# Routing of the expert layer in two parts, the first inside the last dense block

## The diff under test

The first 18 chunks are routed inside the last dense block: the logits of the block before come one to two strips earlier or later than they did, and between the strips VectorE chooses the experts, takes the ranks, finds the expert with the most tokens, places its first 512 tokens in four tiles, and writes their indices and gates. That expert's weights are loaded in four halves through one staging buffer and split in strips 10, 12, 14 and 16, over the part of the dense weights that is done with. TensorE gets the rank and slot matmuls of the 18 chunks in strips 5 and 13 and the transpose of the first gathered rows in the last one. After the block the first expert's four tiles run at once, in straight code; the copy, transpose, logits and routing of the other six chunks are placed between their parts, and the tables of all remaining tiles are built there. The loop over tiles starts at tile 4. The experts are then visited in turn from the first one, always all eight, and the second expert's weights are loaded after the late gates. Buffers and PSUM banks are laid out anew for it. All parts of the computation stay. Lines that are only "..." are left out.

```diff
@@ -44,9 +44,12 @@
 GF = F // P
 GE = FE // P
 NCH = NTOK // P
-NT = (NTOK + E * (P - 1)) // P
-NT0 = NTOK // P
+EC = 18
+TA = 4
+NT = (NTOK - EC * P // E + E * (P - 1)) // P + TA
+NT0 = (NTOK - TA * P) // P + TA
 TT = 32
...
+EXP_AT, RANK_AT, SLOTS_AT = 3, 5, 13
+FIRST_AT = [10, 12, 14, 16]
+LAST_LOGITS = {3: (0, 1), 4: (2,), 5: (3, 4), 6: (5,), 7: (6, 7), 8: (8,), 9: (9, 10), 10: (11,)}
...
+            def first_weights():
+
+                sp.wait_ge(s_visits, 1)
+                e0 = expert(0)
+                for n in range(4):
+                    if n:
+                        sp.wait_ge((s_w1, s_w2)[(n - 1) // 2], (n - 1) % 2 + 1)
+                    sp.dma_start(stage, weight_half(n // 2, n % 2, e0)).then_inc(s_r0, 16)
+
+            def load_weights(r, which, e):
+
+                raw_w, loaded, split = ((raw1, s_r1, s_w1), (raw2, s_r2, s_w2))[which]
+                for p in range(2):
+                    sp.wait_ge(split, 2 * (r - 1) + p + 1)
+                    sp.dma_start(raw_w[:, p * HALF // 2:(p + 1) * HALF // 2], weight_half(which, p, e)
...
                     store(2 * i + half - 1)
                 if attend:
                     load_chunk(b, c0 + 2)
+                else:
+                    first_weights()
...
-            for r in range(2, E):
-                if r + 1 < E:
-                    with sp.If(nvisit > r + 1):
-                        load_weights(r + 1, 0, expert(r + 1))
-                with sp.If(nvisit > r):
-                    load_weights(r, 1, expert(r))
+            for r in range(1, E):
+                e = expert(r)
+                load_weights(r, 0, e)
+                load_weights(r, 1, e)
...
+            stored(EC // SUB)
+            gather(0, 0)
+            gather(1, 1)
+            pool.wait_ge(s_idx, 1)
+            pool.wait_ge(s_tx, 1)
+            gather(2, 0)
+            tile(0, 0)
+            pool.wait_ge(s_tx, 3)
+            pool.wait_ge(s_src, 2)
+            stored(NBLK)
+            gather(4, 0)
+            slot_gates()
+            scatter(1, 1)
+            tile(2, 0)
+            tile(3, 1)
+            pool.wait_ge(s_idx, 2)
+            pool.wait_ge(s_tabs, 1)
+
             n_tiles = pool.value_load(ntile_i[0:1, 0:1], min_val=NT0, max_val=NT)
...
+            def first_high(n):
+
+                act.wait_ge(s_r0, 16 * (n + 1))
+                act.wait_ge(s_h, GF * (NBLK - 1) + 4 * (n + 1))
+                cols = slice(n * HALF // 2, (n + 1) * HALF // 2)
+                act.activation(W[:, 0, 0, cols], stage, ACT.Copy).then_inc((s_hi1, s_hi2)[n // 2], 1)
...
+                    if not attend and g == EXP_AT:
+                        exp_of(early_wide[0], 1)
+                    if not attend and g in FIRST_AT:
+                        first_high(FIRST_AT.index(g))
...
-            act.wait_ge(s_h, GF * NBLK)
-            split_high(0, 0, 0)
             tile_x_high(0)
-            split_high(1, 1, 0, (0,))
-            act.wait_ge(s_tabs, 1)
+            copy_out(NBLK - 1)
             relu(0, 0)
-            split_high(1, 1, 0, (1,))
+            act.wait_ge(s_w2, 2)
+            for s in range(SUB):
+                act.wait_ge(s_lT, s + 1)
+                act.activation(xT_last[s], ps_xT[s], ACT.Copy).then_inc(s_lc, 1)
             relu(0, 1)
             tile_x_high(1)
-            split_high(0, 0, 1, (0,))
+            exp_of(late_wide[0], 2)
             h_high(0)
-            split_high(0, 0, 1, (1,))
             relu(1, 0)
             relu(1, 1)
             tile_x_high(2)
+            act.wait_ge(s_sel, 1)
+            act.activation(slots.rearrange("p (c w t) -> p c w t", w=2, t=TT)[:, :, 0, :],
...
-                if isinstance(j, int) and j == 1:
-                    refill(1, 0, *steer(1))
-                if ahead >= 1:
+                if refills and ahead >= 1:
                     refill(j - 1, 1, *before)
                     refill(j + 1, 0, *after)
 
-            refill(0, 0, *steer(0))
...
+            def lanes(c0, c1):
+
+                for c in range(c0, c1):
+                    ins = dve.tensor_scalar(lane_oh[:, c * P:(c + 1) * P], iota_b, lane_f[:, c:c + 1], None,
+                                            ALU.is_equal)
+                ins.then_inc(s_loh, 1)
+
...
+            def first_expert():
...
+                done(dve.reduce_max(most, early_n, AXX))
+                go(dve.tensor_scalar(taken, most, float(TA * P), None, ALU.min))
...
+                go(dve.tensor_tensor(turn_e, turn_e, e1, ALU.add))
+                dve.tensor_tensor(expert_i, e2, e0, ALU.add).then_inc(s_visits, 1)
...
+            def early_slots():
...
+            def early_indices():
...
+            def first_low(n):
+
+                cols = slice(n * HALF // 2, (n + 1) * HALF // 2)
+                dve.wait_ge((s_hi1, s_hi2)[n // 2], n % 2 + 1)
+                dve.tensor_tensor(W[:, 0, 1, cols], stage, Wf[:, 0, 0, cols], ALU.subtract
+                                  ).then_inc((s_w1, s_w2)[n // 2], 1)
+
+            def route_early(g):
+
+                if g == 1:
+                    route_constants()
+                elif g == 2:
+                    choose(0, EC, early, early_wide)
+                elif g == 4:
+                    gate_parts(0, EC, early[2], early_wide[0], 1)
+                elif g == 6:
+                    dve.wait_ge(s_rank, 1)
+                    first_expert()
+                elif g == 8:
+                    place(0, EC, early)
+                elif g == 9:
+                    early_slots()
+                elif g == 11:
+                    lanes(0, EC)
+                elif g == 14:
+                    early_indices()
 
...
-                    if not first and 3 <= g < 15:
+                    if attend and not first and 3 <= g < 15:
                         gate_logits(m - 1, g - 3)
+                    if not attend:
+                        for q in LAST_LOGITS.get(g, ()):
+                            gate_logits(m - 1, q)
+                        route_early(g)
+                        if g in FIRST_AT:
+                            first_low(FIRST_AT.index(g))
 
             ffn_blocks(dve, shifted)
...
+            def route_tiles():
+
...
+                done(dve.tensor_tensor(base, ends, ntile, ALU.subtract))
+                done(dve.tensor_tensor(by(tmp, E), by(oh, E), outer(base, NCH), ALU.mult))
+                go(dve.reduce_sum(tile_f, by(tmp, E), AXX))
+                place(EC, NCH, late)
+                done(dve.tensor_tensor(tile_f, tile_f, rel_f, ALU.add))
+                dve.tensor_tensor(by(sel, TT), inner(tile_f, TT), outer(iota_t, NCH), ALU.is_equal).then_inc(s_sel, 1)
+                lanes(EC, NCH)
+                dve.wait_ge(s_sel, 1)
+                sl = slots.rearrange("p (c w t) -> p c w t", w=2, t=TT)
+                dve.tensor_tensor(sl[:, :, 1, :], by(sel, TT), inner(chunk1, TT), ALU.mult).then_inc(s_sl, 1)
...
-            done(dve.tensor_scalar(t32[0], t32[0], lastv[:, 1:2], None, ALU.min))
...
-
-
-            split_low(1, 1, 0)
             tile_x_low(1)
-            split_low(0, 0, 1, (0,))
+            dve.wait_ge(s_lg, 1)
+            done(dve.tensor_copy(logits[:, NCH - SUB:NCH, :], by(ps_lg, E)))
+            choose(EC, NCH, late, late_wide)
             h_low(0)
-            split_low(0, 0, 1, (1,))
+            gate_parts(EC, NCH, late[2], late_wide[0], 2)
+            route_tiles()
             tile_x_low(2)
+            scale_y(0, 0, None)
+            late_indices()
+            h_low(1)
+            steering()
+            tile_x_low(3)
+            scale_y(1, 1, None)
+            h_low(2)
+            tile_x_low(4)
+            late_gates()
+            scale_y(2, 0, 16)
 
...
+            h_low(TA - 1)
+            tile_x_low(TA + 1)
+            scale_y(TA - 1, 1, 16)
+            split_low(1, 1, 0)
+            split_low(1, 1, 1)
             dve.wait_ge(s_tabs, 1)
-            refill(0, 0, *steer(0))
-            split_low(1, 1, 1)
-            scale_y(0, 0, None)
-            tile(1, 1, None)
-            with dve.Fori(1, NT0 // 2) as i:
+            refill(TA, 0, *steer(TA))
+            with dve.Fori(TA // 2, NT0 // 2) as i:
                 tile(2 * i, 0, 16 * i)
...
+            def rank_early():
+
+                pe.wait_ge(s_oh, 1)
+                pe.matmul(ps_rank0[:, 0:EC * E], tri_b, oh[:, 0:EC * E], start=True, stop=True, skip_group_check=True)
+                for d in range(1, EC + 1):
+                    last = pe.matmul(ps_rank0[:, d * E:(EC + 1) * E], ones_b, oh[:, 0:(EC + 1 - d) * E],
+                                     start=False, stop=True, skip_group_check=True)
+                last.then_inc(s_rank, 1)
...
+            def slots_early():
+
+                pe.wait_ge(s_tab0, 5)
+                pe.wait_ge(s_loh, 1)
+                for c in range(EC):
+                    last = pe.matmul(ps_inv0, lane_oh[:, c * P:(c + 1) * P], early_tab[:, c * 5 * TA:(c + 1) * 5 * TA],
```

(191 more changed lines are left out.)

447 lines of the change are left out of this document (187 added, 260 removed).

## The program it belongs to

```python
# B, H, S, head_dim = 4, 8, 768, 64;  3072 tokens, d_model 512, d_ff 2048;  8 experts, inner size 1024
def _attn_ref(q, k, v):                       # linear attention with a decaying state per head
    gamma = 1.0 - 2.0 ** (-5.0 - np.arange(H, dtype=np.float32))
    for t in range(S):
        state = gamma[None, :, None, None] * state + np.einsum('bhd,bhe->bhde', k[:, :, t], v[:, :, t])
        y[:, :, t] = scale * np.einsum('bhd,bhde->bhe', q[:, :, t], state)

def _moe_ref(x, w_in, w_out):                 # the dense layer
    h = x @ w_in
    g = np.maximum(h, 0.0) + np.log1p(np.exp(-np.abs(h)))
    return (g @ w_out).astype(np.float32)

def _moe2_ref(x, w_gate, w1, w2):             # the expert layer, one expert for each token
    logits = x @ w_gate
    expert_idx = np.argmax(logits, axis=1)
    probs = np.exp(logits - logits.max(-1, keepdims=True))
    probs /= probs.sum(-1, keepdims=True) + 1e-09
    gate_w = probs[np.arange(N), expert_idx]
    for e in range(E):
        mask = expert_idx == e
        out[mask] = gate_w[mask, None] * (np.maximum(x[mask] @ w1[e], 0.0) @ w2[e])
```

## Baseline

| | us |
|---|---|
| median of 3 runs | 1079.1 (1078.32 to 1081.34) |
| the profiled execution, its own time | 1079.7 |
| its span in the trace | 1077.9 |
| TensorE busy | 1006.7 (93%), 6001 matmuls |
| VectorE busy | 501.6 (47%) |
| ScalarE busy | 437.4 (41%) |
| GpSimd busy | 162.6 (15%) |

### Profiler output for the unedited kernel

The page is one execution under the profiler, slowest core; times in us unless marked ns, Lnnn a source line. Parts: engine busy times, 40 slices in busy tenths (PEclk is TensorE's granted clock), DMA queues, the critical chain, the costliest instruction groups (busy, mean ns, idle before and its releaser), DMA issues.

```text
span 1077.9 us, 19426 instructions
## 1 busy us (share of the span) xinstructions
PE 1006.7 (93%) x6001; PEld 869.4 (81%) x6002; DVE 501.6 (47%) x935; ACT 437.4 (41%) x770; POOL 162.6 (15%) x175
## 2 busy tenths in 40 slices
PE   4799999999999999999999994697999999999996
PEld 3688888888888888888888984476888788888885
DVE  2553266465465465455453456576324634222221
ACT  2554444444444444444435444465324433222221
POOL 2200011010011100100010001302113232111210
PEclk9899999999999999999999996698999999999998
DMA  6642031121211211211210002676314621111110
GB/s 218 246 142 75 26 96 47 37 72 41 64 46 40 69 40 40 70 40 40 69 40 30 1 1 108 239 291 236 143 39 164 224 103 49 39 39 39 49 43 15
DMA packets 28625, 91.82 MB, mean 85 GB/s; under 512 B 4046, under 2 KB 4174, under 8 KB 23312
## 3 DMA queue, kind: packets, MB, share of 16 engines
q1 hardware_dynamic: 23760, 76.48, 20.1%
q0 software_dynamic: 4800, 14.42, 4.0%
HBM read 78.30 MB, written 13.89 MB: 86 GB/s over the span
## 4 chain that ended last, share of the span: by engine, by line
PE 84%; DMA 5%; DVE 4%; issue 2%; ACT 2%; POOL 1%; DVEq 1%; SPq 0%; ACTq 0%; POOLq 0%
PE ps L1064 25%; PE ps L1049 24%; PE ps L1177 13%; PE ps L1152 12%; DMA arena<-w 3%; PE ps L1015 3%; PE ps L1000 2%; PE ps L1162 2%; DVE W L876 2%; PE ps L1028 1%; PE ps L1136 1%; PE ps L1022 1%; ACT W L585 1%; DMA arena<-w_out 1%; POOL arena L414 1%
## 5 line engine op out<-in xcount | busy, mean ns | idle before, releaser
L1049 PE MATMUL ps<-XS,W 128*128 128x384 f32 x1536 | 290.5, 337 | 5.2 <-issue 2.6
L1064 PE MATMUL ps<-W,GS 128*128 128x512 f32 x1152 | 291.6, 397 | 1.3 <-DVE GS L717 1.3
L1049 PEld LDWEIGHTS ps<-XS,W 128*128 128x128 f32 x1536 | 272.2, 188 | 17.9 <-issue 3.3
L1064 PEld LDWEIGHTS ps<-W,GS 128*128 128x128 f32 x1152 | 211.5, 188 | 47.1 <-issue 3.1
L1152 PE MATMUL ps<-W,XS 128*128 (+1 forms) x720 | 180.7, 401 | 5.2 <-DVE XS L880 3.4
L1177 PE MATMUL ps<-W,XS 128*128 (+1 forms) x696 | 168.9, 399 | 8.5 <-DVE XS L886 8.4
L1152 PEld LDWEIGHTS ps<-W,XS 128*128 128x128 f32 x720 | 136.1, 193 | 33.9 <-issue 4.9
L1177 PEld LDWEIGHTS ps<-W,XS 128*128 128x128 f32 x696 | 130.8, 191 | 35.8 <-issue 9.4
L526 ACT ACTIVATE arena<-ps 128x384 f32<-128x384 f32 x128 | 62.8, 491 | 233.8 <-PE ps L1049 231.5
L713 DVE SCALAR_TENSOR_TENSOR arena<-ps,arena 128x384 f32<-128x384 f32 x128 | 71.1, 555 | 152.3 <-ACT arena L530 152.3
L728 DVE CUSTOM_DVE_ANT_0 arena<-arena 128x512 bf16<-128x512 f32 x168 | 128.2, 800 | 0.0
(11 more groups left out here) (127 smaller groups left out, 628.5 us busy)
## 6 DMA issues: line engine op xcount, KB each, us to landing
arena<-w SPq DMA_DIRECT2D x32, 1024.0 KB, 6.9
arena<-kT SPq DMA_DIRECT2D x24, 256.0 KB, 2.8
arena<-qT SPq DMA_DIRECT2D x24, 256.0 KB, 3.2
arena<-v SPq DMA_DIRECT2D x24, 256.0 KB, 4.0
arena<-k SPq DMA_DIRECT2D x24, 256.0 KB, 4.2
x_rows<-arena SPq DMA_DIRECT2D x24, 256.0 KB, 4.9
arena<-w_in SPq DMA_DIRECT2D x4, 1024.0 KB, 8.0
arena<-w_out SPq DMA_DIRECT2D x4, 1024.0 KB, 7.1
```

The source lines that it names most:

```text
L1049: last = pe.matmul(ps_h[g % 2], w_in_s[a][:, g // 4, k_, (g % 4) * P:(g % 4 + 1) * P], xs[half][b][:, k_, :], start=(k_ == 0 and a + b == ...
L1064: last = pe.matmul(ps_x[s], GS[:, g % 2, a, s * P:(s + 1) * P], w_out_s[b][:, g, :], start=(g == 0 and a + b == 0), stop=(g == GF - 1 and ...
```

## Measured

The kernel now needs 1.1% less time.

The kernel after took 1066.4 us (1065.0 to 1069.4) where the kernel before took 1078.7 us in the same comparison; the ratio is 0.989, with a 95% interval of 0.986 to 0.992. That is 12.3 us or 1.1% less where 27 us were forecast, and 1.4 us outside the range of 1040 to 1065 us. The profiled execution has a span of 1067.6 us against 1077.9 us; with 1069.4 us it was the slowest of the four executions of the kernel after, so times read from its trace lie up to 3 us higher than the median.

The account below looks back on a forecast made before the run. The prediction held that TensorE, where the change acts, waits for routing on VectorE, gathered rows and weights: 18.7 + 5.7 + 8.4 = 32.8 us gained, less 6, about 27 us. It forecast 1052 us, between 1040 and 1065.

Parts of the forecast that it names:

- The hole of the routing: After the last dense block, 660 to 690 us: TensorE waits for routing, gathered rows and first weights; 18.7 us idle gained.
- half-speed work: TensorE's 11.3 busy us from 660 to 690 us run at 1.2 GHz; full clock would save about 5.7 us.
- The waits of the second product at the start of the tiles: At the first tiles the second product waits for VectorE, busy with weight splits; all 8.4 us leave TensorE's path.
- The added work in the last block: VectorE, last dense block: about 30 us of new work against 35.7 us idle; 4 us taken as TensorE delay.
- a lump of 9 us: VectorE, last dense block: 18 lane tables at about 0.5 us, about 9 us in one place, with softplus strips waiting behind.
- the late chunks' chain: Before the third tile: some 35 small operations for the six late chunks, of which about 2 us should show.
- The tiles stay the same in number: Loop over tiles: the number of tiles and their matmuls stays, as the busiest expert has more than four tiles.
- The forecast's size: Whole kernel: about 27 us less, from 32.8 us gained minus 6 us charged.

## Afterwards

### Why the prediction was wrong: the waits for weights moved and grew

**The hole of the routing goes away: right, and worth more than forecast.** The prediction took 18.7 us of idle time and 5.7 us of half-speed work from the three windows from 660 to 690 us. It charged 6 us for the added work, 4 of them in the last dense block, so that 20.4 us net were to be gained up to the first tile. The first tile's end came 31.8 us earlier (717.9 to 686.2 us). The three windows held only the core of the hole: from the end of the last dense strip at 650.7 us to the first tile's end at 717.9 us TensorE had been busy 40.6 of 67.2 us at a mean clock of 0.72, so 26.6 us had been idle; after, the same way takes 29.0 us, from 657.2 to 686.2 us. The 31.8 us are of one pair of traces; in two variants with the same program up to there the first tile ended at 681.6 and 684.9 us.

**The waits of the second product at the start of the tiles, 8.4 us, were counted as gained: this is the step that failed.** The prediction said that the change moves all of them off TensorE's path. In fact TensorE's waits for the split of h (the relu's result, which VectorE splits for the second product) grew from 8.4 to 20.8 us, and the way from the first tile's end to the last one's from 350.2 to 370.5 us. It is this loss of 20.3 us that turned a gain of 31.8 us into one of 11.4 us in the trace, 12.3 us in time. The reading of the 8.4 us was off, too: the last of the three waits, 2.7 us, stood at 842 us, in the 11th of the 29 tiles and not at their start, where an earlier routing by itself removes nothing.

The main cause of the measured outcome is the new sequence of visits together with the new order of the loads behind it. Of the 20.3 us, tile 16 (counted from 0) alone makes 15.5: it took 27.7 us where 12.2 are the rule. Starting with the busiest expert (12 tiles) puts two neighbouring one-tile experts in the middle of the run, where weights are refilled two visits ahead; before, they came first. At the same time the change replaced the order in which SyncE asks for weights: before, w1 of a visit came ahead of w2 of the visit before it, now it stands behind it. SyncE's program runs in order, so w1 of one visit was held behind a load whose buffer was still in use, though its own buffer had been free for 9 us; ScalarE and VectorE stood in front of the split of that w1, and the split of h, which TensorE needs at once, stood behind it. With that one pair of loads exchanged tile 16 took 13.8 us, the way over the tiles was 9.4 us shorter, and the kernel took 1054.4 us instead of 1066.4. With the loads left alone and the experts visited in steps of five (modulo eight) instead of one, which parts the two one-tile experts, the way was 13.9 us shorter and the kernel took 1053.1 us.

TensorE's clock adds its share: after the wait of 13.6 us the 24 matmuls of the second product take 7.2 us where 5.7 us are the rule, at a mean granted clock of 0.78; from the end of tile 15 to that of tile 16 it averages 0.75. From 830 to 880 us, before the stall, TensorE had been busy 48.6 of 50.4 us at a clock of 1.00. The Trainium skill, "TensorE: Matmul & The Clock Gate", section "HAM oscillation — how this bites in real kernels", has it that a wait for data, when it is long enough, throttles TensorE again, so that the work behind it starts cold. The trace agrees for this wait and for the one of 3.7 us in tile 4 (7.35 us for the 24 matmuls); behind waits of 1.8 and 1.6 us the same product took 5.75 and 5.7 us.

**A second loss was in the diff and was not priced:** all four halves of the second expert are split in one piece of 8.9 us between tiles 3 and 4. Tile 4 took 18.0 us; with w2's two halves put behind VectorE's work for tile 4 it took 12.8 us.

**The added work in the last block: it fits as forecast, but the lump was another and the price too low.** 18 lane tables (one-hot tables, one for each chunk) were feared as a lump of 9 us and took 3.0 us, 0.17 us each, where the 12 of the kernel before had taken 5.8 us, 0.48 each. What held TensorE up there was the chain of four weight halves through one staging buffer, each with a load of 5.1 to 5.5 us and two splits of 1.9 and 2.3 us: a wait of 3.1 us of a dense strip behind the third split, and one of 3.0 us of the first tile behind the fourth. The first of these waits is read from the trace alone; the second was tested. With the fourth split moved behind the first tile's row split it was gone, and the kernel took 1064.6 us, 1.8 us less, which the noise doesn't resolve. The last dense strip ended 6.5 us later than before (657.2 against 650.7 us), and behind it the first product waited its 3.0 us, where 4 us had been charged in all; this is not what broke the forecast. The 2 us charged for the late chunks' chain lie in tiles 1 and 2, which took 2.9 us more than undisturbed ones; what of that is the chain was not separated.

**The tiles stay the same in number: right.** 29 tiles before and after.

**The forecast's size was within reach:** with the visits in steps of five, the fourth half's split behind the first tile's row split, and the second expert's w2 split behind tile 4, the kernel took 1046.5 us against 1080.4 us of the kernel before beside it, 33.9 us less. From the first tile's end to the last one's it then took 351.8 us, so that 18.7 of the lost 20.3 us came back.

What remains open is how much of the remaining excess over 12.24 us a tile (9.1 us from the first tile's end to the last one's in the fastest variant) could be hidden with two sets of weights at all; that wasn't tried.

### What to carry to other kernels

A wait that a change pushes aside is not gained until one has looked where the same resource is wanted next: when the order of work items is changed, write down their lengths in the new order and walk the refill chain (buffer free, load asked for, split, used) through the shortest ones. Where an engine's program runs in order, a load behind a waiting load, and a needed split behind one that isn't needed yet, can cost more than a transfer does: here one such pair of loads cost 9.4 us over the tiles. Move what the next tile needs ahead of what the next expert needs, and measure tile by tile against the undisturbed interval; that shows a gain at one end and a loss at another which the total hides. Check a gain read from one pair of traces against a variant whose program is the same up to that point: here the first tile's end moved by 4.5 us without any edit before it.

### What the runs showed of the hardware

Some VectorE operations take much longer beside GpSimd ones. In the kernel before, 12 lane tables started beside three GpSimd products and took 5.8 us (the rows are of the kernel before: start us, us, engine, line):

```profile
666.26 5.11 POOL L458 TENSOR_TENSOR arena<-arena 128x768 bf16<-128x768 bf16 x3 [111.26 <-DVE arena L853]
667.09 5.79 DVE L863 TENSOR_SCALAR arena<-arena 128x128 bf16<-128x128 bf16 x12
```

In the kernel after, a comparison of 128x256 elements whose like took 0.41 us before took 5.26 us while such products ran:

```profile
691.91 5.26 DVE L1043 TENSOR_TENSOR arena<-small_tab,arena 128x256 f32<-128x256 f32 x1
692.54 4.34 POOL L489 TENSOR_TENSOR arena<-arena 128x768 bf16<-128x768 bf16 x3
```

18 lane tables with GpSimd idle took 3.0 us. The Trainium skill, "SBUF — State Buffer", section "Who interferes with whom", names a port pair that the two share, held for a whole instruction, for a VectorE operation with two inputs in SBUF against a GpSimd operation that reads SBUF, and for VectorE's two-port modes; both rows agree with it in kind. By the second pair of rows the comparison began 0.6 us before the first product and ended 0.3 us behind the last, so more than one GpSimd instruction lay within its time. TensorE was in the second product of tile 1 meanwhile (693.4 to 699.2 us), and its wait right behind that was 0.6 us; so the 5.26 us cost it no more than that at this place.

TensorE's granted clock differs between executions of the same code. From 660 to 680 us, at the start of the tiles, it was 0.83 in the kernel after and 1.00 where only the later loads were exchanged. Before it TensorE had waited 3.0 us in the first and 2.7 us in the second, and the first 12 matmuls behind the wait took 4.4 and 3.0 us. What made the difference is not shown.
